# Inverse softmax sums turned as eight rows and spread through DRAM, in an attention, mixture and feed-forward kernel

### What does this kernel compute?

```python
scores = scale * q @ k.T + bias;  scores = where(keep, scores, -1e9)
a = exp(scores - max(scores))
a = a / (sum(a, axis=-1) + 1e-09)
attn_out = a @ v                       # then [B*S, H*D] = [1536, 512]
x = moe(attn_out)                      # 8 rounds of row and column scaling, 8 experts
y = (g @ w_out),  g = h * sigmoid(1.702 * h),  h = x @ w_in
```

### What does the change do?

The sums of the exponentials themselves are turned, by one transpose that gives eight rows (heads) of 128 positions. VectorE adds the epsilon and inverts these eight rows. The queue writes them to DRAM (4 KB) and reads them back with two transfers, each of which gives every one of 64 partitions the four heads of its half. The copy on ScalarE, the product on GpSimd and three of four transposes go. The second batch is loaded tile by tile between these transfers. TensorE makes 11 matmuls of ones before it knows the path, and 5 after the first scores.

```diff
-        inv_row = sb(att, "inv_row", [P, H, D])
-        inv_col = sb(att, "inv_col", [P, HD])
+        inv_col = sb(att, "inv_col", [P, HP, P])
+        inv_t = sb(band, "inv_t", [H, P])
-        WARM = 12
+        WARM = 11
+        FILL = 5
+        inv_d = nc.dram_tensor("inv_d", (2, H, P), F32, kind="Internal").ap()
@@ sync
-                sp.wait_ge(s_pv, 2 + HALF * HP)
-                for part in range(3):
-                    load(1, part)
-                sp.wait_ge(s_pv, 2 + 2 * HALF * HP)
-                for part in range(3, len(LOADS)):
-                    load(1, part)
+                def spread_inverse(n):
+                    sp.wait_ge(s_inv, n * 2 + 2)
+                    sp.dma_start(inv_d[n % 2], inv_t[:, :]).then_inc(s_invw, 16)
+                    sp.wait_ge(s_invw, n * 16 + 16)
+                    sp.wait_ge(s_xdiv, 2 + n)
+                    for a in range(2):
+                        sp.dma_start(inv_col[a * D:(a + 1) * D, :, :],
+                                     inv_d[n % 2].rearrange("(x h a) q -> a x h q", a=2, x=1)[a]
+                                     .to_broadcast([D, HP, P])).then_inc(s_icol, 16)
+                for n in range(TT):
+                    spread_inverse(n)
+                    for part, tiles in enumerate(LOADS):
+                        if tiles.stop == n:
+                            sp.wait_ge(s_pv, 2 + n * HP)
+                            load(1, part)
@@ gpsimd, in each tile
-                        pool.wait_ge(s_inv, n * 2 + 2)
-                        pool.wait_ge(s_iturn, n + 1)
-                        pool.tensor_tensor(out=inv_row[:, :, :], in0=exp_inv[...], in1=ones[...],
-                            op=ALU.mult).then_inc(s_irow, 1)
@@ scalar, in each tile
-                def take_inverse(n, src):
-                    act.wait_ge(s_iturn, n + 2)
-                    act.wait_ge(s_xdiv, n + 2)
-                    nc.scalar.copy(inv_col[:, :], src[:, :]).then_inc(s_icol, 1)
@@ vector
+            def invert_turned(n):
+                dve.wait_ge(s_iturn, n + 1)
+                if n:
+                    dve.wait_ge(s_invw, n * 16)
+                nc.vector.tensor_scalar(inv_t[:, :], bank[2][0:H, 0:P], EPS, None, ALU.add).then_inc(s_inv, 1)
+                dve.wait_ge(s_inv, n * 2 + 1)
+                nc.vector.reciprocal(inv_t[:, :], inv_t[:, :]).then_inc(s_inv, 1)
             def divide(n, slot):
-                dve.wait_ge(s_icol, n + 3)
+                dve.wait_ge(s_icol, n * 32 + 32)
...
-                    if j >= 0 and hp == 2:
-                        dve.wait_ge(s_exp, n * H + H)
-                        if n:
-                            dve.wait_ge(s_irow, n)
-                        invert_sums(n, n % 2)
+                    if j >= 0 and hp == HP - 1:
+                        invert_turned(n)
@@ tensor
+            def busy(n):
+                for m in range(n):
+                    pe.matmul(bank[7][:, 0:P], ones[:, :], ones[:, :], start=True, stop=True)
+            pe.wait_ge(s_ones, 1)
+            busy(WARM)
             banded_pe = path(pe)
...
-                    if two:
-                        pe.wait_ge(s_icol, b * QT + i + 1)
+                    if two and isinstance(b, int) and b + i > 0:
+                        pe.wait_ge(s_inv, 2 * (b * QT + i) - 1)
+                    elif two and i:
+                        pe.wait_ge(s_inv, b * (2 * QT) + (2 * i - 1))
...
                 for two in range(2):
                     scores(0, 0, two)
+                busy(FILL)
...
-                    def turn_inverse(n, dst):
-                        pe.wait_ge(s_irow, n + 1)
-                        for k in range(KT):
-                            last = pe.transpose(dst[:, k * P:(k + 1) * P], inv_row[...], ident[:, :])
-                        last.then_inc(s_iturn, 1)
+                    def turn_sums(i):
+                        pe.transpose(bank[2][0:H, 0:P], exp_sum[:, i % 2, :], ident[:, :]).then_inc(s_iturn, 1)
...
                         turn(i, hp)
+                        if hp == HP - 1:
+                            turn_sums(i)
+                            outputs(i, hp - 1)
...
-                        if j:
+                        if j and hp < HP - 1:
                             outputs((j - 1) // HP, (j - 1) % HP)
```

More of the change, by code:

```diff
@@ L181, in attention_moe_ffn @@
         s_xn = sem("s_xn")
-        s_irow = sem("s_irow")
+        s_invw = sem("s_invw")
         s_iturn = sem("s_iturn")
@@ L278, in sums_bank @@
             return bank[6 + n % 2]
-        def inverse_bank(n):
-            return bank[1 if n == TT - 1 else 2]
+        inv_d = nc.dram_tensor("inv_d", (2, H, P), F32, kind="Internal").ap()
         def path(eng):
@@ L511, in _ @@
                                     take_last(QT - 1, QT - 1)
[L512 to L516, removed]
                             if i + 2 < QT and h in (5, 7):
@@ L523, in _ @@
                                     first_rows(QT + i - 2, i % 2)
-                take_inverse(TT - 2, inverse_bank(TT - 2))
                 take_last(TT - 1, QT - 1)
@@ L529, in _ @@
                 round_up(0, 0, plain=True)
-                take_inverse(TT - 1, inverse_bank(TT - 1))
                 round_down(0, 0)
@@ L736, in _ @@
         def _(dve):
-            for s, n in ((s_xdiv, 2), (s_icol, 2), (s_xrest, 2), (s_iturn, 1), (s_tt, 8), (s_tr, 4), (s_pt, 3), (s_pta, 1), (s_pv, 2), (s_xn, 1), (s_xt, 2),
+            for s, n in ((s_xdiv, 2), (s_xrest, 2), (s_tt, 8), (s_tr, 4), (s_pt, 3), (s_pta, 1), (s_pv, 2), (s_xn, 1), (s_xt, 2),
                          (s_xlo, 1)):
@@ L816, in rows_rest @@
                     in1=f32(xT_hi[:, :, cols]), op=ALU.subtract).then_inc(s_xlo, 1)
+            def invert_turned(n):
[5 more added lines that the diff above has]
+                nc.vector.reciprocal(inv_t[:, :], inv_t[:, :]).then_inc(s_inv, 1)
             def divide(n, slot):
-                dve.wait_ge(s_icol, n + 3)
+                dve.wait_ge(s_icol, n * 32 + 32)
                 dve.wait_ge(s_pv, n * HP + (HP + 2))
                 dve.wait_ge(s_xrest, n + 1)
-                nc.vector.tensor_tensor(out=x_row[:, slot, :], in0=sums_bank(n)[:, :], in1=inv_col[:, :],
+                nc.vector.tensor_tensor(out=x_row[:, slot, :], in0=sums_bank(n)[:, :],
+                                        in1=inv_col[:, :, :].rearrange("p h q -> p (h q)"),
                                         op=ALU.mult).then_inc(s_xdiv, 1)
@@ L1461, in outputs @@
                         last.then_inc(s_pv, 1)
-                    def turn_inverse(n, dst):
-                        pe.wait_ge(s_irow, n + 1)
-                        for k in range(KT):
-                            last = pe.transpose(dst[:, k * P:(k + 1) * P],
-                                                inv_row[:, 2 * k:2 * k + 2, :].rearrange("p h d -> p (h d)"),
-                                                ident[:, :])
-                        last.then_inc(s_iturn, 1)
+                    def turn_sums(i):
+                        pe.transpose(bank[2][0:H, 0:P], exp_sum[:, i % 2, :], ident[:, :]).then_inc(s_iturn, 1)
                     PAIRS = QT * HP
@@ L1490, in _ @@
                                 pe.wait_ge(s_v[part], b * 16 + 16)
-                        if j:
+                        if j and hp < HP - 1:
                             outputs((j - 1) // HP, (j - 1) % HP)
[L1493 to L1499, removed]
                     outputs(QT - 1, HP - 1)
-                turn_inverse(TT - 1, inverse_bank(TT - 1))
                 def rows_there(c):
@@ L1506, in rows_there @@
                         pe.wait_ge(s_xlo, 1 + 2)
-                to_first_piece(lambda: pe.wait_ge(s_icol, 2 + TT), rows_there)
+                pe.wait_ge(s_inv, 2 * TT - 1)
+                to_first_piece(lambda: None, rows_there)
             with pe.Else():
```

### What did one profiled run look like?

One profiled execution on the slowest core, in us unless ns is written; L12 is line 12 of the kernel. 1 busy time (PEld: TensorE's weight loads), 2 busy tenths in 40 slices (PEclk: granted clock), 3 DMA queues, 4 the chain that ended last, 5 costly groups with the idle time before them and its releaser, 6 DMA issues.

```text
span 1366.4 us, 21229 instructions
## 1 busy us (share of the span) xinstructions
PE 1347.6 (99%) x7222; PEld 1205.0 (88%) x7222; DVE 864.2 (63%) x1625; ACT 505.2 (37%) x1031; POOL 424.2 (31%) x313
## 2 busy tenths in 40 slices
PE   7999999999999999999999999999999999999999
PEld 5777999999999999999999999999999998888888
DVE  6768676656655555565655555565565578666666
ACT  7973224333322222333332222333333255443332
POOL 6660322222333322222233332222223210233320
PEclk9999999999999999999999999999999999999999
DMA  6511100000011100000001110000000110001102
GB/s 254 209 31 32 32 31 32 32 31 32 32 35 42 47 31 31 31 31 31 31 31 45 38 41 31 31 31 31 31 32 31 48 45 1 31 32 47 35 13 93
DMA packets 19090, 60.73 MB, mean 44 GB/s; under 512 B 2624, under 2 KB 3648, under 8 KB 18496
## 3 DMA queue, kind: packets, MB, share of 16 engines
q1 hardware_dynamic: 19008, 59.80, 12.8%
HBM read 56.64 MB, written 3.15 MB: 44 GB/s over the span
## 4 chain that ended last, share of the span: by engine, by line
PE 95%; DVE 2%; ACT 1%; issue 1%; DMA 0%; POOL 0%; SPq 0%; ACTq 0%; DVEq 0%; POOLq 0%
PE bank L1384 16%; PE bank L1385 16%; PE bank L1386 16%; PE bank L1325 14%; PE bank L1328 14%; PE bank L1327 14%; PE bank L1458 2%; PE bank L1443 2%; PE bank L1421 1%; PE bank L1424 0%; PE bank L1467 0%; DMA gate_raw<-w_gate 0%; PE bank L1288 0%; DVE bank L1029 0%; DVE hid_lo L1034 0%
## 5 line engine op out<-in xcount | busy, mean ns | idle before, releaser
L1384 PE MATMUL bank<-w_hi,hid_hi 128*128 128x512 f32 x960 | 374.4, 390 | 1.3 <-DVE hid_lo L1034 1.3
L1386 PE MATMUL bank<-w_hi,hid_lo 128*128 128x512 f32 x960 | 373.7, 389 | 0.0
L1385 PE MATMUL bank<-w_lo,hid_hi 128*128 128x512 f32 x960 | 373.7, 389 | 0.0
L1112 DVE SCALAR_TENSOR_TENSOR acc<-bank,prob,acc 128x512 f32<-128x512 f32 x336 | 252.1, 750 | 177.9 <-PE bank L1386 176.1
L415 POOL TENSOR_TENSOR w_lo<-raw_up,w_hi 128x1024 fp32r<-128x1024 f32 x40 | 97.4, 2435 | 786.5 <-ACT w_hi L445 786.5
L1325 PE MATMUL bank<-xT_hi,w_hi 128*128 128x384 f32 x704 | 237.8, 338 | 4.6 <-issue 2.4
L1328 PE MATMUL bank<-xT_hi,w_lo 128*128 128x384 f32 x704 | 237.3, 337 | 0.0
L1327 PE MATMUL bank<-xT_lo,w_hi 128*128 128x384 f32 x704 | 236.8, 336 | 0.3 <-issue 0.3
L553 ACT COPY spare<-bank 128x384 f32<-128x384 f32 x72 | 34.6, 480 | 526.6 <-PE bank L1328 526.6
L1386 PEld LDWEIGHTS bank<-w_hi,hid_lo 128*128 128x128 f32 x960 | 180.2, 188 | 37.6
L1384 PEld LDWEIGHTS bank<-w_hi,hid_hi 128*128 128x128 f32 x960 | 180.3, 188 | 37.5 <-issue 1.7
(11 more groups left out here) (131 smaller groups left out, 1568.2 us busy)
## 6 DMA issues: line engine op xcount, KB each, us to landing
raw_up<-w_up SPq DMA_DIRECT2D x40, 512.0 KB, 3.3
raw_dn<-w_down SPq DMA_DIRECT2D x40, 512.0 KB, 3.3
k_sb<-k_band SPq DMA_DIRECT2D x6, 512.0 KB, 6.9
v_sb<-v_band SPq DMA_DIRECT2D x6, 512.0 KB, 7.7
y<-acc SPq DMA_DIRECT2D x12, 256.0 KB, 2.1
q_sb<-qT SPq DMA_DIRECT2D x8, 256.0 KB, 4.6
k_sb<-k_band SPq DMA_DIRECT2D x2, 1024.0 KB, 10.3
v_sb<-v_band SPq DMA_DIRECT2D x2, 1024.0 KB, 12.3
```

The lines of the kernel that those rows point to most:

```text
L1112: last = nc.vector.scalar_tensor_tensor(out=acc[:, i, :], in0=y, scalar=share, in1=acc[:, i, :], op0=ALU.mult, op1=ALU.add)
L1384: pe.matmul(dst, hi, w2_hi[:, j % 2, f, :], start=(f == 0), stop=False)
L1385: pe.matmul(dst, hi, w2_lo[:, j % 2, f, :], start=False, stop=False)
L1386: last = pe.matmul(dst, lo, w2_hi[:, j % 2, f, :], start=False, stop=(f == 1))
```

### How long did it take before?

| | us |
|---|---|
| median of 3 runs | 1368.85 (1368.12 to 1369.46) |
| the profiled execution | 1368.29, span 1366.4 |
| TensorE busy in the span | 1347.6 (99%) |
| VectorE, ScalarE, GpSimd busy | 864.2, 505.2, 424.2 |
| 20 to 30 us: TensorE, ScalarE, VectorE, GpSimd busy of 10.00 | 9.96, 9.65, 7.72, 7.04 |
| 10 to 20 us: bytes moved | 406 GB/s |

### Faster or slower?

The edit cost 0.99% of the run time.

The changed kernel took 1381.76 us (median of 4 runs, 1381.23 to 1382.23), the kernel before beside it 1368.48 us: a ratio of 1.0099, 95% interval 1.0086 to 1.0111. It is slower by 13.3 us.

The account below looks back on a forecast made before the run. In the attention stage no engine was taken as free: TensorE almost without idle time, ScalarE busy nearly throughout, VectorE close to the bound. Sum: 1368.85 - 4.4 - 0.8 + 6 + 1.5 + 0.6, about 1371.8 us; range 1363.5 to 1376.5.

Parts of the forecast that it names:

- The first trip: First division, VectorE: the write of the inverses waits behind the first batch's loads, reads about 30 us; stall some 6 us.
- slow matmuls: TensorE after the stall of the first trip through DRAM: matmuls run slow, 0.6 us allowed.
- The later trips: Attention tiles after the first trip: trips have a whole tile's time; 1.5 us allowed behind the second batch's loads.
- The gain: Attention stage: time saved by less work in each tile, 4.4 us, and by a faster start, about 0.8 us.
- shorter tiles: Attention tiles: ScalarE copy and TensorE transposes removed, net gain 0.4 us a tile, 0.4 x 11 = 4.4 us.
- the warm start: Kernel start, TensorE: matmuls of ones make the first transposes faster, mostly hidden behind other engines; about 0.8 us gained.
- my estimate: VectorE's reciprocal in each tile: over 128 elements on a partition instead of 8 (203 ns), 0.5 us more.

### Why was the prediction right on the direction and wrong on the size?

The main cause of the 13.3 us: the inverses make a trip through DRAM (a 4 KB write, then two reads) while bulk loads of 256 KB to 1 MB each (q, k, v and the first weights) occupy the DMA engines, and VectorE, then TensorE, wait for it. With the bulk loads ahead of the trips left out and every transfer of the trip kept, the kernel took 1368.27 us; with the trip left out and the bulk loads kept, 1368.26 us; as changed, 1381.76 us.

**The first trip: its cost near, its two parts mis-sized.** I forecast that the first write would wait behind the first batch's loads until about 27 us, that the division would stand at about 30 us, and that this costs 6 us, with 0.6 us for slow matmuls. The reads were issued at 26.31 us and the division stood at 29.96 us. The part measures 7.5 us, by the run that kept only the first batch's bulk (ratio to the kernel before 1.0050, against 0.9995 without bulk). The wait began earlier than I said: not at the division but at the second tile's inversion, since the rows have one buffer. That changed the place, not the size; with two buffers for the rows the kernel took 1381.54 us.

The granted TensorE clock fell in this stall. Windows of the changed kernel (us, busy time and count of PE, PEld, DVE, ACT and POOL, granted clock, DMA share, GB/s):

```profile
10.00:20.00 10.00, 8.78 (x75) 5.44 (x76) 8.04 (x33) 8.68 (x33) 6.62 (x5) 1.00 1.03 404
20.00:30.00 10.00, 5.16 (x44) 3.97 (x45) 3.41 (x12) 4.22 (x15) 2.43 (x2) 0.82 0.60 231
30.00:40.00 10.00, 10.00 (x101) 7.44 (x99) 8.78 (x30) 7.72 (x24) 5.67 (x4) 0.84 0.35 107
```

After 4.84 us without matmuls, four transposes took 1.11 us (0.66 before the stall): the lower level, 1.2 GHz, until about 33 us; from 28 to 32 us the granted clock was 0.50. The same sequence of matmuls, from the start of a tile's scores, shows what that cost:

```profile
26.72 0.58 PE L1427 MATMUL bank<-split_hi 64*128 64x256 f32 x2 [4.84 <-DVE inv_t L813]
...
28.30 1.11 PE L1450 MATMUL bank<-ident,score 128*128 128x128 f32 x4
...
33.02 0.71 PE L1465 MATMUL bank<-probT,v_sb 128*64 128x128 f32 x8
...
36.12 0.39 PE L1427 MATMUL bank<-split_hi 64*128 64x256 f32 x2
...
39.69 0.66 PE L1465 MATMUL bank<-probT,v_sb 128*64 128x128 f32 x8
```

It took 33.02 - 26.72 = 6.30 us after the stall and 39.69 - 36.12 = 3.57 us one tile later, so slow matmuls cost about 2.7 us, an estimate from these rows, where I had put 0.6; and TensorE stood still for 4.84 us, where I had put 6. That 6.6 us came near 7.5 us is in part luck: the two errors run against each other.

**The later trips: the step that failed most.** I wrote that later trips have a whole tile's time and allowed 1.5 us behind the second batch's loads. They cost 6.7 us (ratio 1.0099 with all loads, against 1.0050 with the first batch's alone). A tile's time is largely used up by an undisturbed trip. These rows are from the run without bulk loads, of the third tile:

```profile
29.48 0.27 SPq L317 DMA_DIRECT2D inv_d<-inv_t  x1
31.02 1.23 SPq L321 DMA_DIRECT2D inv_col<-inv_d  x2
...
36.88 0.69 DVE L829 TENSOR_TENSOR x_row<-bank,inv_col 128x512 f32<-128x512 f32 x1
```

The tile's reciprocal began at 28.51 us, its write was issued at 29.48 us, the two reads from 31.02 to 32.25 us, and with 3.0 us from issue to landing they were there at about 35 us; the division that needs them stood at 36.88 us. So some 2 us are free. Of the 1.5 us between write and reads the queue waited 1.2 us for the division of the tile before, not for the write. With the second batch's loads in front, 5.1 and 7.0 us passed between write and reads in the changed kernel, 3.6 and 5.5 us of it in waiting for the write after that division was done. TensorE then stood for 1.47 us until 63.68 us and for 1.64 us until 78.82 us, and behind the first of these stops its granted clock was 0.50 from 65 to 67 us. The change itself put these loads between the trips: before, the second batch came in two portions and met no small transfer.

**The gain: right in the tiles, lost behind them, and the second step that failed.** I forecast 4.4 us from shorter tiles and 0.8 us from the warm start. Without bulk loads the last tile's last turn came at 84.84 us, 4.6 us ahead of the 89.48 us of before (without the trip at 85.61 us, 3.9 us ahead). So 6.62 us a tile is about what I took, though the reciprocal rose to 942 ns (203 before), 0.24 us more than my estimate. But the first expert matmul came only 3.25 us earlier (91.59 against 94.84 us), the span of that execution was 1.8 us shorter (1364.6 against 1366.4 us), and the time of all executions only 0.05% (0.7 us) lower, within its interval. So of the 5.2 us forecast nothing is left that is clear of noise. Two things that I had not counted lie there. On VectorE the last tile's inversion now stands ahead of the division of the tile before, which started 1.98 us after the last turn instead of 0.13 us, and which the weights' rounding on ScalarE follows; TensorE's wait for the first weights grew from 0.8 to 2.8 us. And around the row-scaling chain TensorE idles in both kernels, but the clock is lower for longer: 1.00, 0.83 and 0.75 from 104 to 116 us before, 0.91, 0.50 and 0.74 without bulk. That the clock explains the rest of the lost gain is read from these windows and was not tested alone.

Summed: 7.5 + 6.7 - 0.7 (the rest of the change, ratio 0.9995) = 13.5 us, which is the measured ratio again, since the parts were taken as its steps; the forecast was 6.6 + 1.5 - 5.2 = 2.9. Of the 10.6 us between them the first trip makes 0.9, the later trips 5.2 and the missing gain 4.5.

### What carries over to other kernels?

A small transfer on the path is priced by what else the DMA engines carry at that moment: here the same 4 KB write held its queue for 1.7 us at most or for 9.9 us, and the trip as a whole cost nothing that could be measured without bulk loads (1368.27 us with it, 1368.26 us without). Before a round trip through DRAM replaces work on engines, lay its undisturbed length beside the slack of the next reader, and count every bulk load that may be under way in that slack; a queue of its own for the bulk loads did not help measurably here (1381.35 us). And follow a gain to the end of its stage: 4.6 us won in the tiles left nothing that could be measured.

### What did the runs show of the hardware?

- A reciprocal over 8 partitions x 128 elements took 942 ns on VectorE, over 128 partitions x 8 elements 203 ns: of these two shapes with 1024 elements each, the one with more elements on a partition took longer, by (942 - 203) / 120, about 6 ns for each, an estimate from two points. Turning the data into few partitions made this operation longer, though the elements are the same.
- Two transfers, each of which spread 2 KB to 128 KB, landed in a median of 3.0 us and together took 1.23 us to issue in most tiles; the queue's issue time is part of such a trip.
- Bulk loads on one queue slowed small reads on another: issued from 45.11 us, used at 54.34 us, 9.2 us later, where the median from issue to landing was 3.0 us.
- After TensorE had stood for 4.84 us its granted clock was 0.50 from 28 to 32 us, and the next 3.6 us of work took 6.3 us: by this estimate the stop was paid for again by more than half its length.
